# Second layer's first product as seven block products over pairs of token tiles

## The edit

Two token tiles and the two halves of width 512 in, 512 out, make a 2 x 2 block product with blocks of [128 x 256] by [256 x 512]. The new kernel forms it from seven block products of six matmuls each. Pool makes four sums of weight blocks (T1 to T4) and splits all seven weight operands; it also makes four sums of token blocks per pair (S1 to S4). ScalarE copies four products out of PSUM (`snap`), VectorE combines them into the negated first product in SBUF with a running minimum (`sum_up`), and the exp reads SBUF. Exps and deviations now stand in pairs. The products use three PSUM banks; some accumulate on top of an earlier product. The loops of the second layer are unrolled over six pairs.

```diff
+A11, A12, A22, S1, S2, S3, S4 = range(7)
+B11, B21, B22, T1, T2, T3, T4 = range(7)
+PRODUCTS = [(A11, B11), (S1, T1), (A12, B21), (S2, T2), (S4, B22), (S3, T3), (A22, T4)]
+NPROD, SNAPS, SUMS = 7, 4, 4
...
+    U_BANK, V_BANK, W_BANK = 2, 3, 0
+    PROD_BANK = [U_BANK, W_BANK, V_BANK, U_BANK, W_BANK, U_BANK, V_BANK]
+    FRESH = [True, True, True, False, False, False, True]
+    SNAP_OF = [0, 1, 3, 5]
+    SUM_OF = [(2, 0, 0, 0), (4, 2, 0, 1), (5, 1, 1, 1), (6, 3, 1, 0)]
...
-            sp.dma_start(w2_in_raw[:, :, :], w2_in).then_inc(w2_in_sem, 16)
+            for s in range(2):
+                for f in range(HALF2):
+                    sp.dma_start(w2_in_raw[:, 2 * s + f, :, :],
+                                 w2_in[:, 2 * s:2 * s + 2, 512 * f:512 * (f + 1)]).then_inc(w2_in_sem, 16)
...
+            def w2_in_split(n, b):
+
+                pool.tensor_copy(w2_hi_of[b], w2_raw_of[b]).then_inc(w2_in_hi_done, 1)
+                pool.wait_ge(w2_in_hi_done, n + 1)
+                pool.tensor_tensor(w2_lo_of[b], w2_raw_of[b], w2_hi_of[b], ALU.subtract).then_inc(w2_in_ready, 1)
+
+            pool.wait_ge(w2_in_sem, 16 * 4)
+            pool.wait_ge(h_done, FC1 * (TILES1 - 1))
+            pool.wait_ge(w1_in_ready, FC1 * (TILES1 - 1) + 4)
+            b11, b12, b21, b22 = (w2_in_raw[:, n, :, :] for n in range(4))
+            pool.tensor_tensor(w2_raw_of[T1], b12, b11, ALU.subtract).then_inc(w2_in_step, 1)
+            pool.tensor_tensor(w2_raw_of[T3], b22, b12, ALU.subtract).then_inc(w2_in_step, 1)
+            pool.wait_ge(w2_in_step, 1)
+            pool.tensor_tensor(w2_raw_of[T2], b22, w2_raw_of[T1], ALU.subtract).then_inc(w2_in_step, 1)
+            pool.wait_ge(w2_in_step, 3)
+            pool.tensor_tensor(w2_raw_of[T4], b21, w2_raw_of[T2], ALU.subtract).then_inc(w2_in_step, 1)
+            w2_in_split(0, B11)
+            w2_in_split(1, B21)
+            w2_in_split(2, B22)
+            w2_in_split(3, T1)
+            w2_in_split(4, T2)
+            w2_in_split(5, T3)
+            pool.wait_ge(w2_in_step, 4)
+            w2_in_split(6, T4)
+
+
+            def y_sum(k):
+
+                raw = [[y_raw[:, 2 * s:2 * s + 2, (2 * k + u) * P:(2 * k + u + 1) * P] for s in range(2)] for u in range(2)]
+                sums = [y_sums[:, k % 2, n, :, :] for n in range(4)]
+                pool.wait_ge(y_out_act, 2 * (k // 2 + 1))
+                pool.wait_ge(y_out_dve, 2 * (k // 2 + 1))
+                if k < 2:
+                    pool.wait_ge(w1_out_ready, FC1 * (TILES1 - 1) + 11)
+                else:
+                    pool.wait_ge(y_ready, 3 * (k - 1))
+                pool.tensor_tensor(sums[0], raw[1][0], raw[1][1], ALU.add).then_inc(y_summed, 1)
+                pool.tensor_tensor(sums[2], raw[0][0], raw[1][0], ALU.subtract).then_inc(y_summed, 1)
+                pool.wait_ge(y_summed, 4 * k + 1)
+                pool.tensor_tensor(sums[1], sums[0], raw[0][0], ALU.subtract).then_inc(y_summed, 1)
+                pool.wait_ge(y_summed, 4 * k + 3)
+                pool.tensor_tensor(sums[3], raw[0][1], sums[1], ALU.subtract).then_inc(y_summed, 1)
+
+            for k in range(PAIRS2):
+                y_sum(k)
...
 
-            def y_high(i, u):
-
-                nc.scalar.activation(y_hi[:, u, :, :], y_raw[:, :, bass.ds(i * P, P)], ACT.Copy).then_inc(y_hi_done, 1)
+            def y_high(k, part):
+
+                hi = y_hi[k % 2]
+                if part == 0:
+                    dst, src = hi[:, A11:A12 + 1, :, :].rearrange("p a c t -> p (a c) t"), y_raw[:, :, 2 * k * P:(2 * k + 1) * P]
+                elif part == 1:
+                    dst, src = hi[:, A22, :, :], y_raw[:, 2:4, (2 * k + 1) * P:(2 * k + 2) * P]
+                else:
+                    act.wait_ge(y_summed, 4 * (k + 1))
+                    dst = hi[:, S1:S4 + 1, :, :].rearrange("p a c t -> p (a c t)")
+                    src = y_sums[:, k % 2, :, :, :].rearrange("p a c t -> p (a c t)")
+                nc.scalar.activation(dst, src, ACT.Copy).then_inc(y_hi_done, 1)
...
+            def snap(k, n):
+
+                prod = SNAP_OF[n]
+                act.wait_ge(prod_done, NPROD * k + prod + 1)
+                nc.scalar.activation(snaps[:, n, :], ps[:, PROD_BANK[prod], :], ACT.Copy).then_inc(snap_done, 1)
+
+            def exp_tile(i):
+                u = i % 2
+                act.wait_ge(ff_max_done, i + 1)
+                nc.scalar.activation(expo[:, u, :], neg_h[:, u, :], ACT.Exp, scale=-1.0, bias=ff_negmax[:, u:u + 1],
+                                     accum_out=ff_sum[:, u:u + 1]).then_inc(ff_exp_done, 1)
...
+            for k in range(PAIRS2):
+                last = k == PAIRS2 - 1
+                snap(k, 0)
+                snap(k, 1)
+                if k > 0 and not last:
+                    act.wait_ge(prod_done, NPROD * k)
+                    act.wait_ge(y_out_dve, 2 * ((k + 1) // 2 + 1))
+                    act.wait_ge(y_out_act, 2 * ((k + 1) // 2 + 1))
+                    for part in range(3):
+                        y_high(k + 1, part)
+                snap(k, 2)
+                if k > 1:
+                    out_copy(2 * k - 3)
+                if k > 0:
+                    ln_high(2 * k - 2)
+                exp_tile(2 * k)
+                snap(k, 3)
+                exp_tile(2 * k + 1)
+                if k == 0:
                     y_out(TILES1 - 1)
+                if last:
+                    deviation(2 * k)
+                if k > 0:
+                    ln_high(2 * k - 1)
                 if not last:
+                    deviation(2 * k)
+                    deviation(2 * k + 1)
+                if k > 0:
+                    out_copy(2 * k - 2)
+            deviation(TILES2 - 1)
+            out_copy(TILES2 - 3)
+            ln_high(TILES2 - 2)
+            ln_high(TILES2 - 1)
+            out_copy(TILES2 - 2)
+            out_copy(TILES2 - 1)
...
+            def sum_up(k, n):
+
+                prod, part, u, f = SUM_OF[n]
+                if n == 2:
+                    dve.wait_ge(snap_done, SNAPS * (k + 1))
+                    first = snaps[:, 3, :]
+                else:
+                    dve.wait_ge(prod_done, NPROD * k + prod + 1)
+                    dve.wait_ge(snap_done, SNAPS * k + part + 1)
+                    first = ps[:, PROD_BANK[prod], :]
+                dve.tensor_tensor_reduce(
+                    out=neg_h[:, u, 512 * f:512 * (f + 1)], in0=first, in1=snaps[:, part, :],
+                    scale=-1.0, scalar=-LOWEST, op0=ALU.add, op1=ALU.min, accum_out=ff_parts[:, u, f:f + 1]).then_inc(sum_done, 1)
+
+            def lowest(i):
+                u = i % 2
+                dve.wait_ge(sum_done, 2 * i + 2)
+                dve.tensor_tensor(ff_negmax[:, u:u + 1], ff_parts[:, u, 0:1], ff_parts[:, u, 1:2], ALU.min).then_inc(ff_max_done, 1)
...
+            for k in range(PAIRS2):
+                last = k == PAIRS2 - 1
+                if k > 0:
+                    norm(2 * k - 2)
+                    norm(2 * k - 1)
+                sum_up(k, 0)
+                if k > 0 and not last:
+                    for part in range(3):
+                        y_low(k + 1, part)
+                sum_up(k, 1)
+                lowest(2 * k)
+                if k > 0:
+                    ln_low(2 * k - 2)
+                sum_up(k, 2)
+                weigh(2 * k)
+                count(2 * k)
+                sum_up(k, 3)
+                lowest(2 * k + 1)
+                variance(2 * k)
+                if last:
+                    ln_low(2 * k - 1)
+                    norm(2 * k)
+                weigh(2 * k + 1)
+                if 0 < k and not last:
+                    ln_low(2 * k - 1)
+                count(2 * k + 1)
+                variance(2 * k + 1)
+                if k == 0:
+                    y_out(TILES1 - 1)
+            norm(TILES2 - 1)
+            ln_low(TILES2 - 2)
+            ln_low(TILES2 - 1)
...
-            def expand(i, u):
-
-                pe.wait_ge(y_ready, i + 1)
-                for f in range(HALF2):
-                    for c in range(DC):
-                        for m, (y, w) in enumerate(((y_hi, w2_in_hi), (y_hi, w2_in_lo), (y_lo, w2_in_hi))):
-                            last = mm(ps[:, f_bank(u) + f, :], y[:, u, c, :], w[:, c, 512 * f:512 * (f + 1)],
-                                      start=(c == 0 and m == 0), stop=(c == DC - 1 and m == 2))
-                last.then_inc(ff_done, 1)
-
+            def product(k, n):
+
+                a, b = PRODUCTS[n]
+                if n == 0:
+                    pe.wait_ge(y_ready, 3 * (k + 1))
+                    wait(pe, snap_done, SNAPS * k)
+                    wait(pe, sum_done, SUMS * k - 1)
+                if n == 2:
+                    wait(pe, sum_done, SUMS * k)
+                if n == 6:
+                    pe.wait_ge(sum_done, SUMS * k + 1)
+                if 3 <= n <= 5:
+                    pe.wait_ge(snap_done, SNAPS * k + n - 2)
```

(145 more changed lines are left out.)

137 lines of the change are left out of this document (71 added, 66 removed).

## What the kernel has to compute

```python
def _moe_ref(x, w_in, w_out) -> np.ndarray:
    h = np.maximum(x @ w_in, 0.0)
    return (h * h @ w_out).astype(np.float32)

def _moe2_ref(x, w_in, w_out, g_ln) -> np.ndarray:
    h = x @ w_in
    h_max = np.max(h, axis=-1, keepdims=True)
    e = np.exp(h - h_max)
    sm = e / (np.sum(e, axis=-1, keepdims=True) + 1e-09)
    solu = h * sm
    mu = np.mean(solu, axis=-1, keepdims=True)
    var = np.mean((solu - mu) ** 2, axis=-1, keepdims=True)
    ln = (solu - mu) / np.sqrt(var + 1e-06) * g_ln
    return (ln @ w_out).astype(np.float32)

def reference(**kwargs):
    ...
    attn_out = _attn_ref(**attn_kwargs)
    B, H, S, D = attn_out.shape
    x = np.ascontiguousarray(attn_out.transpose(0, 2, 1, 3)).reshape(B * S, H * D)
    x = _moe_ref(x=x, **moe_kwargs)
    return _moe2_ref(x=x, **moe2_kwargs)
```

## Baseline

| | |
|---|---|
| time, median of 3 | 494.42 us |
| span of the profiled execution | 492.2 us |
| PE (TensorE matmul) busy | 480.5 us, 98% |
| DVE (VectorE) busy | 285.6 us, 58% |
| ACT (ScalarE) busy | 249.7 us, 51% |
| POOL (GpSimd) busy | 109.1 us, 22% |

### Profiler output for the unedited kernel

How to read it: one execution, slowest core, us unless ns; L and a number is a source line. 1 busy time by engine, 2 the same in 40 slices (tenths; PEclk the granted TensorE clock), 3 DMA queues, 4 the chain that set the end, 5 groups by cost and what they waited for, 6 DMA issues and landing times.

```text
span 492.2 us, 7826 instructions
## 1 busy us (share of the span) xinstructions
PE 480.5 (98%) x2742; PEld 388.0 (79%) x2742; DVE 285.6 (58%) x673; ACT 249.7 (51%) x539; POOL 109.1 (22%) x134
## 2 busy tenths in 40 slices
PE   7899998999999999999999999999999999999997
PEld 4667766788888888888888888888888888888885
DVE  6788784468756444443454344335487666666651
ACT  4899994543344344434434443344356555455431
POOL 4776765089995000000000000000000000000000
PEclk9999999999999999999999999999999999999999
DMA  6665765530000000000000000000000000000001
GB/s 200 219 208 205 267 228 174 192 153 0 0 0 0 1 0 1 0 0 0 0 1 0 0 0 0 1 0 1 0 1 21 23 21 21 21 21 21 21 31 54
DMA packets 11578, 25.97 MB, mean 53 GB/s; under 512 B 3360, under 2 KB 5664, under 8 KB 11296
## 3 DMA queue, kind: packets, MB, share of 16 engines
q1 hardware_dynamic: 11552, 25.64, 14.7%
HBM read 22.48 MB, written 3.15 MB: 52 GB/s over the span
## 4 chain that ended last, share of the span: by engine, by line
PE 93%; DVE 3%; ACT 2%; issue 1%; POOL 1%
PE ps L1043 27%; PE ps L1058 27%; PE ps L1093 13%; PE ps L1072 13%; PE ps L926 4%; PE ps L971 3%; PE ps L935 2%; PE ps L1079 2%; DVE probs L695 2%; PE ps L981 1%; ACT probs L501 1%; POOL probs L425 1%; PE ps L1100 1%; DVE x_lo L720 0%; ACT pt_sb L510 0%
## 5 line engine op out<-in xcount | busy, mean ns | idle before, releaser
L557 ACT ACTIVATE ps<-ps 128x512 f32<-128x512 f32 x48 | 27.9, 582 | 141.4 <-PE ps L1043 141.4
L808 DVE CAST act_hi<-act_sq 128x512 fp32r<-128x512 f32 x48 | 21.7, 451 | 126.9 <-ACT act_sq L562 124.1
L1043 PE MATMUL ps<-x_hi,w_in_hi 128*128 128x512 f32 x192 | 75.2, 392 | 0.2 <-issue 0.2
L1043 PE MATMUL ps<-x_hi,w_in_lo 128*128 128x512 f32 x192 | 74.8, 389 | 0.0
L1043 PE MATMUL ps<-x_lo,w_in_hi 128*128 128x512 f32 x192 | 74.7, 389 | 0.0
L1058 PE MATMUL ps<-act_hi,w_out_hi 128*128 128x512 f32 x192 | 74.7, 389 | 0.0
L1058 PE MATMUL ps<-act_hi,w_out_lo 128*128 128x512 f32 x192 | 74.7, 389 | 0.0
L1058 PE MATMUL ps<-act_lo,w_out_hi 128*128 128x512 f32 x192 | 74.7, 389 | 0.0
L425 POOL TENSOR_TENSOR probs<-probs,row_inv 128x512 f32<-128x512 f32 (+1 forms) x48 | 45.7, 973 | 21.7 <-DVE row_inv L708 21.7
L501 ACT ACTIVATE probs<-probs,neg_max 128x272 f32<-128x272 f32 (+2 forms) x96 | 46.8, 493 | 6.3 <-DVE neg_max L695 6.3
L1043 PEld LDWEIGHTS ps<-x_hi,w_in_hi 128*128 128x128 f32 x192 | 36.0, 187 | 9.0 <-issue 1.6
(11 more groups left out here) (97 smaller groups left out, 832.6 us busy)
## 6 DMA issues: line engine op xcount, KB each, us to landing
w_in_raw<-in_w_in SPq DMA_DIRECT2D x8, 512.0 KB, 3.6
w_out_raw<-in_w_out SPq DMA_DIRECT2D x8, 512.0 KB, 4.5
v_sb<-in_v SPq DMA_DIRECT2D x16, 192.0 KB, 3.5
out<-out_sb SPq DMA_DIRECT2D x12, 256.0 KB, 2.0
k_sb<-in_k_t SPq DMA_DIRECT2D x7, 408.0 KB, 6.7
q_sb<-in_q_t SPq DMA_DIRECT2D x7, 384.0 KB, 5.3
w_in_raw<-in_w_in SPq DMA_DIRECT2D x1, 2048.0 KB, 8.1
w_out_raw<-in_w_out SPq DMA_DIRECT2D x1, 2048.0 KB, 12.6
```

The source lines that it names most:

```text
L557: nc.scalar.activation(ps[:, H_BANK + u, :], ps[:, H_BANK + u, :], ACT.Relu).then_inc(relu_done, 1)
L808: dve.tensor_copy(act_hi[:, u, :], act_sq[:, u, :]).then_inc(act_hi_done, 1)
L1043: last = mm(ps[:, H_BANK + u, :], w[:, u, c, :], x[:, c, t * TILE1:(t + 1) * TILE1], start=(c == 0 and m == 0), stop=(c == DC - 1 and m == 2))
```

## Forecast, written ahead of the run

The prediction took TensorE to bound the second layer. Its sum was 494.4 - 8.2 + 2.7 + 2.6 = 491.5 us; it predicted 491.7 us, 8 in 10 between 487.5 and 497.

## Timing with the edit

The edit cost 3.3% of the run time.

The new kernel takes 510.39 us (median of 4 runs, 508.33 to 510.98) against 493.96 us before (4 runs): ratio 1.0329, 95% interval 1.0306 to 1.0352. It is slower by 16.4 us. The forecast was 491.7 us, between 487.5 and 497.

A forecast was written before the change was run, and what follows sets the result against it.

The forecast's parts named there:

- Pool's weight work: Pool's weight sums were to fit in time that Pool now spends idle; no term for them stood in the sum.
- The saving: First product, second layer: 42 block matmuls a pair instead of 48, 1.36 us a pair, 8.2 us over six pairs.
- the chain of row work: ScalarE and VectorE, second layer: about 21 us a round against TensorE's new 22.15, so middle pairs keep their gain.
- The strongest way to slower: Combining reduction with running minimum costs 1.2 us, not 0.65, for 512 columns; round about 23.2 us, kernel about 499.
- The stalls at the ends: Second layer, first and last pairs: TensorE stalls of about 2.7 and 2.6 us, added to the time.
- one of 2.7 us after pair 0: ScalarE reaches pair 1's first copy late, behind both exps, the layer-one copies and both deviations: about 2.7 us of stall.
- one of 2.6 us in the last pair: The low half of tile 9 waits behind exp and the deviation's table load: about 2.6 us of stall.

## Review

### Why the prediction was wrong

**The main cause: Pool's weight work was priced at nothing.** The forecast said that the weight sums fit in time in which Pool was idle. They do fit there: Pool begins at 269 us and is done at 308, long before the first block product. But they don't leave VectorE alone. Between 269 and 309 us each of VectorE's four instructions a chunk waited out one whole Pool instruction of 1024 columns (1.2 to 2.7 us), its copy went from 0.43 to 2.6 us and its longest subtraction from 0.69 to 2.9, a chunk took 8.2 us where TensorE needs 5.44, and the first layer took 12.1 us longer. Cutting Pool's instructions to 512 columns, with the same elements moved, brought the kernel from 510.4 to 499.4 us; leaving the weight sums out gave 498.2 and a first layer as long as before; and the kernel before, with the same Pool instructions beside it and nothing else changed, went from 494.0 to 507.4 us with 1024 columns and to 495.8 with 512. The profile before held a warning: VectorE's subtraction has a mean of 813 ns over the whole kernel, and 693 where Pool is idle. The forecast read Pool's free slices as free of charge, and didn't ask what Pool's instructions do to an engine whose result TensorE waits for.

**The saving was right.** 48 block matmuls became 42 a pair, 1.36 us. In the trace a middle pair takes 22.2 us for 23.6, without a gap, so the chain of row work that was estimated at 21 us a round does fit. The strongest way to slower that was named, a combining reduction of 1.2 us, did not happen: it takes 0.69 us and 0.08 for its running minimum.

**The stalls at the ends were seen and mis-sized.** The forecast had one of 2.7 us after pair 0 and one of 2.6 us in the last pair, 5.3 us in all; the trace has 2.5 and 2.7 us there, so both were right in place and length, and the instructions named stand ahead of them on ScalarE. Two things were missing. One is a third gap of 1.9 us: ScalarE's order puts the copy of tile 9's output ahead of the high part of tile 10, so the second product of tile 10 waits for a result that has nothing to do with it. The other is the clock: after each of the three gaps the granted clock was 0.57 to 0.59 over 4 us, and twelve matmuls took 4.61 us instead of 2.72. So the stalls cost 12.8 us and not 5.3. Changing the order of instructions of the last pair alone gave 6.9 us back (503.5 us), that of the first pairs 2.5 more (501.0 us), with no work taken away. The clock's part isn't a constant: in the trace of the kernel without the weight sums the same gaps of 2.5 and 1.9 us were followed by matmuls at nearly full speed.

**What each error is worth.** The forecast added -8.2 and 5.3 us to 494.4 and got 491.5; the trace adds -8.2, 12.8 and 12.1, 16.7 in all. In the forecast's own sum, with the stalls sized right and Pool still free it would have been 499.0 us, with Pool priced and the stalls as they were 503.6, with both 511.1. Either error alone takes it past the upper bound of 497.

**What would make it faster.** With Pool in pieces of 512 columns and both orders changed, the kernel takes 489.5 us, 0.991 of the kernel before (0.9895 to 0.9924): more than half of the 8.2 us then show. The rest is held by 1.8 us in the first layer and about 2 us in the second, most of it at the first pairs. A kernel that moved one copy to close a gap of 1.1 us there took 489.8 us: a later gap of 0.6 us stood in its place, at the next tile.

### What to carry to other kernels

Work given to an idle Pool is charged to VectorE by the instruction, where both read SBUF. Where TensorE waits for VectorE once a chunk, count VectorE's instructions in a chunk, take for each the length of one of Pool's instructions in place of its own where that is longer, and compare the sum with the chunk: four of them gave 8.2 us here beside pieces of 1024 columns, and 5.2 beside 512, for a chunk of 5.44. If it doesn't fit, cut Pool's instructions before moving them, for each wait goes by the length of one of them and not by how much Pool moves in all. And price each gap that a reordering opens in TensorE with the slow matmuls that can follow it: gaps of 1.9 to 2.7 us cost up to twice their length here.

### What the runs showed of the hardware

Pool and VectorE took strict turns: from 280 to 306 us, beside Pool instructions of 1024 columns, every VectorE instruction waited out one of them, and none waited for two: each ended 0.3 to 0.6 us behind the end of the next Pool instruction. Writing alone, at the same load (37.6 of 40 us), left VectorE's two-input subtraction at 0.69 us.

After gaps of 1.9, 2.5 and 2.7 us TensorE ran for a while at the lower of its two clocks, 1.2 GHz for 2.4: the granted clock over the 4 us behind them is 0.57 to 0.59, and matmuls of 512 columns start 0.43 us apart where they start 0.227 apart otherwise. The Trainium skill, page "TensorE: Matmul & The Clock Gate", section "Wait — 56ns, not 53.3ns?", gives 426.7 ns from start to start for this size at the lower clock; the trace agrees with its 0.43. The timeline of TensorE behind the gap of 2.5 us:

```profile
375.54 0.50 PE L1284 MATMUL ps<-t_hi,y_hi_odd 128*128 128x512 f32 x1 [2.54 <-ACT snaps L720]
375.87 0.39 PE L1284 MATMUL ps<-t_lo,y_hi_odd 128*128 128x512 f32 x1
376.10 0.47 PE L1284 MATMUL ps<-t_hi,y_lo_odd 128*128 128x512 f32 x1
376.37 0.63 PE L1284 MATMUL ps<-t_hi,y_hi_odd 128*128 128x512 f32 x1
376.80 0.63 PE L1284 MATMUL ps<-t_lo,y_hi_odd 128*128 128x512 f32 x1
```

The first matmuls still run at speed; the fall comes about 0.6 us after the work has begun again. It doesn't follow every such gap. In the kernel without the weight sums, whose matmuls stand in the same order, twelve matmuls took 2.9 us behind the gap of 2.5 us, 4.40 behind the one of 2.7 and 3.02 behind the one of 1.9. What decides between the two is open. Behind gaps of 1.1 us twelve matmuls took 3.00 to 3.02 us for 2.72, with no stretch at 0.43.
